# Attention with values that are multiplied with the router first, and other orders behind it

**Profile.** One profiled execution on the slowest core, in us unless ns is written; L12 is line 12 of the kernel. 1 busy time (PEld: TensorE's weight loads), 2 busy tenths in 40 slices (PEclk: granted clock), 3 DMA queues, 4 the chain that ended last, 5 costly groups with the idle time before them and its releaser, 6 DMA issues.

```text
span 340.0 us, 6803 instructions
## 1 busy us (share of the span) xinstructions
PE 331.5 (97%) x2554; PEld 301.3 (89%) x2554; DVE 234.9 (69%) x516; ACT 177.7 (52%) x301; POOL 83.0 (24%) x79
## 2 busy tenths in 40 slices
PE   7999999989998999999999999999999999999996
PEld 7888888789898899898898998998989998889986
DVE  7889888789956808539357367185382899999910
ACT  2343765325616527346356265373473987567422
POOL 4656798548840000000000000000400740000000
PEclk9999999999999999999999999999999999999999
DMA  7999994325995684664936937736311541100112
GB/s 210 416 402 396 404 391 176 94 89 202 372 359 195 248 306 125 262 232 130 351 138 221 340 108 275 289 123 247 122 35 64 151 133 47 46 33 34 62 62 93
DMA packets 31293, 67.85 MB, mean 200 GB/s; under 512 B 3025, under 2 KB 3537, under 8 KB 31136
## 3 DMA queue, kind: packets, MB, share of 16 engines
q1 hardware_dynamic: 25760, 56.11, 46.0%
q0 software_dynamic: 2880, 7.14, 6.4%
q10 hardware_dynamic: 2624, 4.22, 3.3%
HBM read 55.08 MB, written 14.68 MB: 205 GB/s over the span
## 4 chain that ended last, share of the span: by engine, by line
PE 69%; DVE 8%; POOL 7%; DMA 7%; issue 4%; ACT 3%; SPq 0%; ACTq 0%; POOLq 0%; DVEq 0%
PE bank L1331 66%; POOL x_slots L566 3%; DMA x_in<-x_slots 2%; DMA x_slots<-zeros,empty_u 2%; DVE w_raw L1262 2%; POOL w_sp L533 2%; PE bank L1488 2%; DMA qkv_sb<-qkv 2%; DVE w_sp L1062 1%; POOL x_slots L525 1%; POOL q_scaled L505 1%; ACT w_raw L794 1%; DMA x_slots<-x_all,slot_u 1%; DVE w_sp L1226 1%; DVE scores_sb L934 1%
## 5 line engine op out<-in xcount | busy, mean ns | idle before, releaser
L1331 PE MATMUL bank<-w_sp,h_sp 128*128 128x512 f32 (+1 forms) x480 | 106.9, 382 | 0.1
L1331 PEld LDWEIGHTS bank<-w_sp,h_sp 128*128 128x128 f32 x480 | 86.4, 188 | 16.8 <-DVE w_raw L1277 0.3
L1331 PE MATMUL bank<-x_sp,w_sp 128*128 128x256 f32 x768 | 93.7, 284 | 0.0
L1331 PEld LDWEIGHTS bank<-x_sp,w_sp 128*128 128x128 f32 x768 | 93.2, 192 | 0.6
L1062 DVE TENSOR_TENSOR w_sp<-w_raw,w_sp 128x1024 fp32r<-128x1024 f32 x64 | 77.8, 1257 | 10.8 <-ACT w_sp L652 10.5
L652 ACT ACTIVATE w_sp<-w_raw 128x1024 fp32r<-128x1024 f32 x68 | 68.6, 1056 | 13.6 <-PE bank L1331 13.5
L1141 DVE SCALAR_TENSOR_TENSOR h_sp<-bank,h_sp 128x512 fp32r<-128x512 f32 x32 | 22.0, 689 | 55.1 <-ACT h_sp L693 55.1
L693 ACT ACTIVATE h_sp<-bank 128x512 fp32r<-128x512 f32 x32 | 19.1, 598 | 45.4 <-PE bank L1331 45.3
L594 POOL DMA_INDIRECT x_all<-y_slots,early_u x3 | 3.9, 1284 | 144.4 <-DMA y_slots<-y_out 143.8
L1331 PE MATMUL bank<-w_sp 128*128 128x384 f32 x192 | 35.4, 338 | 0.5 <-ACT w_sp L780 0.5
L1331 PEld LDWEIGHTS bank<-w_sp 128*128 128x128 f32 x192 | 33.4, 188 | 2.0 <-DVE w_sp L1226 0.8
(11 more groups left out here) (153 smaller groups left out, 389.3 us busy)
## 6 DMA issues: line engine op xcount, KB each, us to landing
w_raw<-w SPq DMA_DIRECT2D x32, 1024.0 KB, 5.9
qkv_sb<-qkv SPq DMA_DIRECT2D x22, 512.0 KB, 8.8
x_in<-x_slots SPq DMA_DIRECT2D x7, 512.0 KB, 6.6
y_slots<-y_out ACTq DMA_DIRECT2D x7, 512.0 KB, 5.4
out<-x_in SPq DMA_DIRECT2D x11, 256.0 KB, 2.0
x_slots<-zeros SPq DMA_DIRECT2D x1, 1024.0 KB, 13.5
w_raw<-w_val SPq DMA_DIRECT2D x1, 1024.0 KB, 5.4
w_raw<-w_out SPq DMA_DIRECT2D x1, 1024.0 KB, 6.7
```

The source lines that it names most:

```text
L1331: return nc.tensor.matmul(o, lhsT, rhs, start=start, stop=stop, skip_group_check=free)
```

**Starting point.**

| what | value |
|---|---|
| time, median of 3 | 341.77 us |
| profiled execution | 341.86 us, its span 340.0 us |
| TensorE busy | 331.5 us (97%) |
| TensorE weight loads busy | 301.3 us (89%) |
| VectorE busy | 234.9 us (69%) |
| ScalarE busy | 177.7 us (52%) |
| GpSimd busy | 83.0 us (24%) |
| last tile's matmuls begin / expert 0 begins | 61.01 us / 72.09 us |
| granted TensorE clock | full, in all 40 slices |

**Reference program.**

```python
_attn_ref:  # lam-decayed linear attention, per head, in blocks of 64
    intra = (q_blk @ k_blk.T * lam ** (i - j) for i >= j) @ v_blk
    inter = (q_blk * lam ** (pos + 1)) @ kv_state
    out = intra + inter
    kv_state = lam ** block * kv_state + (k_blk * lam ** (block - 1 - pos)).T @ v_blk
_moe_ref:   # x: attention's rows, 1536 x 512; 8 experts, 512 -> 1024 -> 512
    logits = x @ w_gate
    local_gate = sigmoid(x @ w_local)
    e = argmax(logits[s]) if s == 0 or local_gate[s] < 0.5 else previous e
    out[s] = softmax(logits[s])[e] * (relu(x[s] @ w1[e]) @ w2[e])
_moe2_ref:  # 1536 x 512
    gate = sigmoid(causal depthwise convolution of x with 5 taps)
    out = (gate * (x @ w_val)) @ w_out
```

**Patch.** The values of a tile are transposed (`turn_values`), multiplied with the router's columns of their heads (`values_routed`) and copied beside the values as nine more columns a head (`v_ext`, 73 columns). State and output are 73 wide too, so that the product with the scores, now the stationary operand, gives the rows of x and each head's part of the logits at once; `xT`, `w_x` and `rows_and_logits` go. Further: ScalarE takes the copy `hold_fresh` from VectorE; the weights of the first expert are loaded and split behind other tiles, and VectorE rather than GpSimd takes the first half of unit 1's low part; the routes and one-hot rows of the last four tiles come in another order; the load of expert 2's rows waits for the first two clearing transfers alone, and the SyncE queue for the others afterwards; the last expert's rows are stored from SyncE's queue, and the overflow count is read ahead of the last expert.

```diff
 LATE = 4
-SPLIT_FROM = 5
-UNITS_FROM = 6
+SPLIT_FROM = 7
+UNIT_BEHIND = {6: 0, 7: 1, 9: 2, 11: 3}
+DR = D + E + 1
 RING = 4
...
-        w_x = sb("w_x", [P, DT, P + E + 1])
+        w_diag = sb("w_diag", [P, PAIRS, 2 * (E + 1)])
...
-            state = sb_early("state", [P, B, PAIRS, D])
-            state_dec = sb_early("state_dec", [P, B, PAIRS, D])
-            xT = sb_early("xT", [P, 2, DT, P])
+            state = sb_early("state", [P, B, PAIRS, DR])
+            state_dec = sb_early("state_dec", [P, B, PAIRS, DR])
+            v_ext = sb_early("v_ext", [P, 2, H, DR])
+            vT = sb_early("vT", [P, PAIRS, P])
...
-        ps_x = two_banks[:, :].rearrange("p (d n) -> p d n", d=DT)
-        ps_kv, ps_xT, ps_pick, ps_route = bank[4:8]
+
+
+        ps_x = [pair[:, :].rearrange("p (h n) -> p h n", h=H) for pair in x_banks]
+        ps_v = [ps[:, 0:PAIRS, P - 2 * (E + 1):P] for ps in ps_x]
...
                 load_tile(t)
-                if 0 <= t - UNITS_FROM < RING:
-                    load_unit(0, t - UNITS_FROM)
+                if t in UNIT_BEHIND:
+                    load_unit(0, UNIT_BEHIND[t])
...
                 for i in range(RING):
                     if i == RING - 1:
                         sp.wait_ge(first.xt, 2 * e + 4)
-                        sp.wait_ge(emptied, 16 * 2 * (E - CLEARED))
+                        sp.wait_ge(next_emptied, 16 * 2)
                         sp.dma_start(x_in[:, :, :], slot_rows[bass.ds(e + 2, 1)].squeeze(0)).then_inc(first.x_in, 16)
...
                     sp.dma_start(unit_dst(i), src.rearrange("(a p) n -> p a n", p=P)).then_inc(w_in[i], 16)
+                sp.wait_ge(emptied, 16 * 2 * (E - CLEARED - 1))
...
+
+            for n, (a, cols, _) in enumerate(LAST_PARTS):
+                sp.wait_ge(first.y_kept, E + n)
+                sp.dma_start(y_rows[E - 1][:, a, cols], y_out[:, a, cols]).then_inc(first.y_stored, 16)
...
-                if 0 <= half < 3:
-                    split_lo_half(half // 2, half % 2)
+                if 0 <= half < 2:
+                    split_lo_half(0, half)
...
                 for a in range(2):
                     nc.gpsimd.indirect_dma_start(
                         x_slots, bass.IndirectOffsetOnAxis(ap=empty_u[:, e, a:a + 1], axis=0), zeros[:, 0:DM], None,
-                        bounds_check=SLOTS - 1, oob_is_err=False).then_inc(emptied, 16)
+                        bounds_check=SLOTS - 1, oob_is_err=False).then_inc(emptied if e else next_emptied, 16)
...
+            act.wait_ge(w_diag_ok, 1)
+            for half in range(2):
+                r = slice(half * D, (half + 1) * D)
+                cols = slice(half * (E + 1), (half + 1) * (E + 1))
+                nc.scalar.activation(w_diag[r, :, cols], w_router_sb[r, :, :], ACT.Copy).then_inc(w_diag_ok, 1)
...
             def keep_x(t):
                 act.wait_ge(logit_ok, t + 1)
-                nc.scalar.activation(x_all[:, t, :].rearrange("p (d n) -> p d n", d=DT), ps_x[:, :, 0:P],
+                nc.scalar.activation(x_all[:, t, :].rearrange("p (a s d) -> p s a d", a=PAIRS, s=2),
+                                     ps_x[t % 2][:, :, 0:D].rearrange("p (s a) d -> p s a d", s=2),
                                      ACT.Copy).then_inc(x_kept, 1)
 
-            def keep_xT(t):
-                act.wait_ge(xT_ok, t + 1)
+            def copy_values(t):
+                act.wait_ge(kv_in[t % RING], 16 * (t // RING) + 16)
                 if t >= 2:
                     act.wait_ge(x_ok, t - 1)
-                nc.scalar.activation(xT[:, t % 2].rearrange("p a n -> p (a n)"), ps_xT[:, :],
-                                     ACT.Copy).then_inc(xT_kept, 1)
+                nc.scalar.activation(v_ext[:, t % 2, :, 0:D], qkv_sb[:, t % RING, 3].rearrange("p a (s d) -> p (a s) d", s=2),
+                                     ACT.Copy).then_inc(v_rows_ok, 1)
+
+            def keep_vT(t):
+                act.wait_ge(vT_ok, t + 1)
+                if t:
+                    act.wait_ge(vw_ok, t)
+                nc.scalar.activation(vT[:, :, :].rearrange("p a n -> p (a n)"), ps_vT[t % 2], ACT.Copy).then_inc(vT_kept, 1)
+
+            def route_values(t):
+                act.wait_ge(vw_ok, t + 1)
+                nc.scalar.activation(v_ext[:, t % 2, :, D:DR].rearrange("p (a s) n -> p a s n", s=2),
+                                     ps_v[t % 2].rearrange("p a (s n) -> p a s n", s=2), ACT.Copy).then_inc(v_ok, 1)
+
+            def hold_fresh(t):
+                act.wait_ge(pickT_ok, t + 1)
+                if t >= 2:
+                    act.wait_ge(rank_ok, t - 1)
+                nc.scalar.activation(hold[:, t % 2, :], ps_pick[Q:Q + E, 0:P], ACT.Copy).then_inc(hold_ok, 1)
...
+            keep_vT(0)
+            copy_values(0)
+            route_values(0)
             for t in range(TILES + 1):
                 if t == 4:
                     act.dma_start(conv_c[:, :, :], conv_t).then_inc(conv_in, 16)
+                if t >= 1:
+                    keep_x(t - 1)
+                if t + 1 < TILES:
+                    copy_values(t + 1)
                 if B <= t < KEPT:
                     decay_state(t)
-                if t >= 1:
-                    keep_x(t - 1)
-                if t < TILES:
-                    keep_xT(t)
-                if t > TILES - LATE:
+                if 2 <= t < TILES:
+                    hold_fresh(t - 2)
+                if t + 1 < TILES:
+                    keep_vT(t + 1)
+                if t == TILES:
                     high_late(t - 1)
                 if SPLIT_FROM <= t < SPLIT_FROM + 6:
                     i = (t - SPLIT_FROM) // 2
                     split_hi(i, (t - SPLIT_FROM) % 2, (w_in[i], 16), None, hi_ok[i])
+                if t + 1 < TILES:
+                    route_values(t + 1)
+                if TILES - LATE < t < TILES:
+                    high_late(t - 1)
...
-                        act.dma_start(y_rows[e][:, a, cols], y_out[:, a, cols]).then_inc(first.y_stored, 16)
...
-            expert(E - 1, True, False)
-
             act.wait_ge(routed_ok, 1)
             n_over = act.snap(act.value_load(n_over_i[0:1, 0:1], min_val=0, max_val=OVER))
+            expert(E - 1, True, False)
+
...
                 dve.wait_ge(x_ok, t + 1)
-                nc.vector.tensor_reduce(logit[:, t, :], ps_x[:, :, P:P + E + 1].rearrange("p d e -> p e d"), AX_X,
+                nc.vector.tensor_reduce(logit[:, t, :], ps_x[t % 2][:, :, D:DR].rearrange("p h e -> p e h"), AX_X,
                                         ALU.add).then_inc(logit_ok, 1)
...
                     if run >= 2:
                         dve.wait_ge(route_ok, run - 1)
-                    held = mark(nc.vector.tensor_copy(hold[:, r, :], ps_pick[Q:Q + E, 0:P]))
+                    if run < TILES - 2:
+                        dve.wait_ge(hold_ok, run + 1)
+                    else:
+                        dve.wait_ge(pickT_ok, run + 1)
+                        held = mark(nc.vector.tensor_copy(hold[:, r, :], ps_pick[Q:Q + E, 0:P]))
...
             for t in range(TILES):
+                if t >= 1:
+                    sum_logits(t - 1)
                 if t:
                     mask(t, 0)
                     mask(t, 1)
-                if t >= 1:
-                    sum_logits(t - 1)
                 if t < B and t < KEPT:
...
             hot_slots(TILES - 4)
+            hot_slots(TILES - 3)
             sum_logits(TILES - 1)
             routing(None, TILES - 2, TILES - 1)
-            hot_slots(TILES - 3)
+            hot_slots(TILES - 2)
             routing(None, TILES - 1, None)
-            hot_slots(TILES - 2)
             hot_slots(TILES - 1)
...
             x_parts(first, 0)
-            split_lo(1, slice(UNIT // 2, UNIT), (hi_ok[1], 2), lo_ok[1])
+            for half in range(2):
+                split_lo(1, slice(half * UNIT // 2, (half + 1) * UNIT // 2), (hi_ok[1], half + 1), lo_ok[1])
...
 
                 pe.wait_ge(scaled_ok, scaled_by(t))
                 pe.wait_ge(state_ok, t - 1)
-                pe.wait_ge(xT_kept, t)
+                pe.wait_ge(v_ok, t + 1)
                 for a in range(PAIRS):
                     for s in range(2):
                         r = slice(s * D, (s + 1) * D)
-                        mm(ps_xT[r, a * P:(a + 1) * P], state[r, t % B, a, :], q_scaled[r, t % 2, a, :],
+                        mm(ps_x[t % 2][:, s * PAIRS + a, 0:DR], q_scaled[r, t % 2, a, :], state[r, t % B, a, :],
                            a == 0, False, True)
 
             def keys_values(t):
-                pe.wait_ge(kv_in[t % RING], 16 * (t // RING) + 16)
+                pe.wait_ge(v_ok, t + 1)
+                pe.wait_ge(v_rows_ok, t + 1)
                 pe.wait_ge(scaled_ok, scaled_by(t))
                 if t:
                     pe.wait_ge(state_ok, t)
                 for a in range(PAIRS):
                     for s in range(2):
                         r = slice(s * D, (s + 1) * D)
```

(154 more changed lines are left out.)

**Estimate beforehand.** TensorE was taken to bound the kernel almost throughout. Terms of 1 - 0.4 + 1.8 + 0.9 + 0.5 gave about 3.8 us faster; the forecast was 338.3 us, range 335.5 to 347.

**After the run.** Slower: a run takes 5.7% more time than it did.

The changed kernel takes 361.11 us (median of 4 runs, 360.23 to 364.06) against 341.79 us before: a ratio of 1.0572 (95% interval 1.0542 to 1.0602), 19.3 us slower. The profiled execution took 364.06 us, its span is 362.2 us, and TensorE is busy for 352.2 us of it. The mean granted clock differed between the four: 0.976 in this one, 0.937 in the one of 361.84 us, 0.990 and 0.995 in the other two. Ratios leave out executions at a lower clock that took over 1.5% more than the fastest of their kernel; there were two, both in the experiments (348.3 and 365.07 us).

The account below looks back on a forecast made before the run.

Parts of the forecast that it names:

- short matmuls are still bounded by their moving columns: Attention tiles: moving columns set the pace, so 1.2 us for the multiplication within the tile, about 1.0 for turning and routing.
- The sum per tile: Steady attention tile: all changed steps together make it some 0.1 to 0.2 us shorter, 1 us in all.
- The part between tiles: Between attention tiles: TensorE's work there was to take 0.4 us less.
- The way to the other side: Short matmuls: weight loading bounds them, about 115 ns each; tile 1.2 us longer, kernel about 350 us; slower altogether 0.31.
- the sign that should have weighed more: Weight loads in the earlier profile: 190 ns for 128 columns against 137 ns for 64, cited for the slower outcome.
- Ahead of tile 2 the loss: Start of attention: about 0.4 us more before the first tile, where values must be turned first.
- Routing starts about 1.8 us earlier behind the last tile: Behind the last tile: logits no longer wait for the xT copy and its multiplication; called the sure gain, 1.8 us.
- The two gains further on: Experts: the 0.94 us wait for expert 2's rows goes; store queue and overflow count save about 0.5 us behind the last.

**Why the prediction was wrong.**

The forecast was 338.3 us, 3.5 us faster than the 341.79 us of before (the sum of its terms says 3.8); the kernel took 361.11 us, 19.3 us more. The main cause is the price of short TensorE multiplications whose weights fill all 128 columns: a steady attention tile takes 5.95 instead of 4.85 us, 9.75 us over tiles 2 to 11, and the same steps make up the larger part of about 6 us that are lost ahead of tile 2. With these weights in two halves of 64 columns a tile took 4.97 us, and tile 2 began 2.8 us earlier.

- **The step that failed: "short matmuls are still bounded by their moving columns".** From it the product within the tile was priced at 1.2 us, and turning the values and multiplying them with the router at 1.0 us. They take 1.74 us and 0.44 + 0.94 us. Each pass of the product within the tile takes 109 ns, whether it moves 73 columns (1.74 us for 16 passes) or, in a version that moves 31 more in seven of eight heads, 104 (1.74 us again). With the weights in two halves of 64 columns, side by side in the array, the same products took 1.08 and 0.52 us, and a tile 4.97 us; that kernel as a whole took 356.83 us, as new waits ate about half of the gain. So the weights, 128 float32 columns at a time, and not the columns moved, set the pace of these two products. By the Trainium skill, "TensorE: Matmul & The Clock Gate", section "LDWEIGHTS (loading the stationary operand)", a load takes the number of weight columns over 1.2, in ns, whatever the rows; by estimate that is 107 ns for 128 columns. The 109 ns from pass to pass agree with it. The recorded times of the loads don't show it, as loads overlap: their mean is 200 ns. Where the weights have 128 columns but only 64 rows, passes came closer, every 57 ns in the scores (16 in 0.91 us).
- **The sum per tile is loose.** The terms (1.2 us where it was 1.04, 1.0 more, 0.4 less, 1.21 dropped) give 0.45 us less for a tile, and 0.2 us if the old steps are read from start to start (0.97 and 1.05 us); the forecast took 0.1 to 0.2. That is small beside the 1.1 us that a tile became longer.
- **The part between tiles was to get 0.4 us shorter**, as it moves 73 columns instead of 128. It takes 1.04 us where it took 1.02: its columns came down, but it now loads 128 weight columns a pass (64 rows), twice as many as before. That the weights decided here too is likely, not shown; no run changed this step alone. The keys and values went from 0.51 to 0.67 us, though their weights stayed at 64 columns and only the moved ones rose from 64 to 73; no run explains that.
- **The way to the other side was named with its mechanism and a price per pass near the measured one** (about 115 ns, a tile 1.2 us longer; measured 109 ns and 1.1 us). But every way of being slower together got a chance of 0.31, and the range ended at 347 us, below the 350 us that this way gave. The rows of before had the sign that should have weighed more: loads took 190 ns with 128 columns and 137 ns with 64, about 0.8 ns a column, so by estimate 128 columns need some 105 ns, while 73 moving columns need about 70 (a pass of 137 took 131 ns). Before, the product within the tile had 64 weight columns for 128 moving ones; the change exchanged the two operands.
- **Ahead of tile 2 the loss was put at 0.4 us; it is about 6.** Tile 2's scores begin at 14.45 us before and at 20.42 in a version of the changed kernel with the first expert's weights loaded, and their low part split, as before. Three multiplications of values with the router (0.94 to 1.06 us each), the turning of three tiles' values (0.5 to 0.65 us each) and two products within a tile (1.81 and 1.85 us, before 0.98 and 0.89) stand there against one dropped rows-and-logits step (1.14 us). With the weights in halves tile 2 begins at 17.59 us. In the profiled execution of the changed kernel some 4 us more went to half clock from about 12.5 to 22.5 us. A version that filled TensorE's waits ahead of that stretch with idle multiplications came without it (360.91 us in all), but so did three versions that didn't fill them, so its cause is open.
- **"Routing starts about 1.8 us earlier behind the last tile" did not come true.** The logits of the last tile are summed 1.96 us behind the tile's last product (83.63 against 81.67), before it was 2.01 us (64.04 against 62.03). TensorE indeed has them earlier, but in the new order VectorE first makes tile 9's one-hot rows, which wait for a route (0.43 us) and take 1.07 us, beside an instruction of GpSimd; the same step for tile 8 took 0.35 us. That is read from the trace; the order wasn't tried alone.
- **The two gains further on are real, and hidden.** From expert 0 to the end the version with the weight work put back took 265.97 us, the kernel before 267.91: 1.94 us less, where 1.4 were forecast (0.9 for expert 2's rows, 0.5 behind the last expert). In the changed kernel it is 268.75 us, because of a new wait of 2.66 us in expert 0.
- **The moved weight work got no price; it costs 4.8 us** (356.27 us with it put back, 361.11 without). In the two profiles it is 4.0 us, the start left out: 2.8 from expert 0 on and 1.2 behind the tiles. The first is the wait of 2.66 us: VectorE's extra split moves a small step to where GpSimd splits, and there it takes 2.87 instead of 0.17 us. The Trainium skill, "SBUF — State Buffer", section "Terms", has VectorE and GpSimd share one pair of ports that is held for a whole instruction while the other is blocked. The 2.87 us beside GpSimd's 2.41 us fit that, though by the profile the VectorE step began 0.42 us ahead; no run here tells it from another cause of a stop. Of the 1.2 us behind the tiles the rows of expert 0 make 0.25 (they land 2.87 instead of 3.12 us behind the tiles), the rest is a shorter time at half clock. The rows come late in both, as a weight load runs beside the scatter that they need: it took 5.15 and 4.86 us, and 2.76 before, with the load long done. On the old attention the moved weight work with the two gains came to 343.54 us, 1.5 us slower than before.

With the weight work put back the span is 14.3 us longer than before: 6.0 ahead of tile 2 and 9.7 in the later tiles, which belong to the new attention, and 0.5 behind them, less 1.9 from expert 0 on.

**What to carry to other kernels.**

Price a float32 matmul by both of its sides and take the larger: here a pass with 128 weight columns on all 128 rows took 109 ns with 73 and with 104 moved columns, and 118 ns with 18, so a formulation that makes the long operand the weights and moves 18 or 73 columns loses what it saves in columns. Weigh it by pass and by weight columns before counting moved columns, and try two halves of 64 weight columns side by side where the shape can't be turned: they took 1.08 instead of 1.74 us here. A weight load or a split that is shifted to a free-looking place should be checked for what else runs there: a scatter on the way to the next stage, or an instruction of another engine that it slows. And when a wait gets shorter in an experiment, look at the wait ahead of it before crediting the edit: 0.95 us less for rows came with 0.71 us more for VectorE.

**What of the hardware was not expected.**

- TensorE's granted clock fell to half (1.2 of 2.4 GHz) at waits for expert 0's rows of 0.75, 1.70, 1.71, 1.75 and 2.56 us and came back some 3 to 7 us later, while TensorE was busy. Before, a wait of 0.63 us left it full, but so did one of 1.58 us in the version with the weights in halves of 64 columns. The wait of 2.66 us in expert 0 left it full in two kernels and was followed by some 3.4 us at half clock in two others. The wait alone doesn't tell it.
- TensorE stood up to 2.73 us with nothing awaited in the profile, four times in the version with twice as many, shorter instructions and once, for 1.52 us, in the one with idle multiplications in TensorE's early waits. Each time a load on the instruction queue had begun 2.2 to 3.0 us before TensorE went on; these two kernels have 21 and 19 such loads, all others 18 and no such wait. That the loads cause the waits was not tested.
- A VectorE step of twelve elements per partition took 2.87 us beside a GpSimd instruction of 2.41 us, and 0.17 us when it came 1.6 us ahead of one. A VectorE split beside such an instruction took 3.30 us, alone 1.22.
